# Window attention with values as the stationary operand, two heads side by side, and one attention stream for the later tiles

### What does this kernel compute?

```python
# q, k, v: (2, 8, 768, 64) float32; n_sink = 4, window = 128
scores = (1.0 / np.sqrt(D)) * np.matmul(q, k.transpose(0, 1, 3, 2))
keep = (pos[None, :] < n_sink) | ((rel >= 0) & (rel < window))   # rel = query - key
a = softmax(np.where(keep, scores, -1e9))
x = np.matmul(a, v)                          # heads joined: 1536 tokens x 512
h = x @ w_in                                 # 512 x 2048
g = np.where(h >= 1, h, np.where(h <= -1, 0, (h + 1) ** 2 / 4))
x = g @ w_out                                # 2048 x 512
y = (sigmoid(x @ w_gate) * (x @ w_val)) @ w_out2   # 512 x 1536, 1536 x 512
```

### What does the change do?

For tiles 1 and 2 the values of one key block and one head (128 x 64) are the stationary operand, and the probabilities of one or two query blocks (128 or 256 columns) move. The two heads of a pair go to the two column halves of the array. The result is channels by tokens, so `turn_x` falls away; the reciprocals of the row sums are widened to 128x512 on VectorE, transposed in four pieces, copied by ScalarE and multiplied in. Segments of the later tiles have at most two query blocks (tile 2 has two segments in place of one of four), the sinks are weighed block by block, eight buffers of transposed probabilities stand in place of three, and the gather of tile 0's sinks moves from VectorE to ScalarE. The attention of tiles 1 and 2 is one sorted list, so that tile 2's may begin before the first network has ended on tile 0; what is left of tile 1 is still issued there at once. The places of the steps in both lists are new numbers.

```diff
-EARLY, LATE, STAGES, GDEPTH, PTN, OUTS, VALUES, RAWS = 13, 18, 3, 3, 3, 4, 3, 3
+EARLY, LATE, STAGES, GDEPTH, PTN, OUTS, VALUES, RAWS = 13, 18, 3, 3, 8, 4, 3, 3
...
-                if mine:
-                    self.segments.append((t, b, mine))
+                size = max(len(mine), 1) if t == 0 else 2
+                self.segments += [(t, b, mine[n:n + size]) for n in range(0, len(mine), size)]
...
+    def products_of(self, j):
+        qbs = self.job(j)[4]
+        found = [(qbs[0] - 1, 0, P, self.place_of(j, 0) * P)] if qbs[0] > 0 else []
+        for n, qb in enumerate(qbs):
+            found.append((qb, (2 * n + 1) * P, (1 if qb == qbs[-1] else 2) * P, self.place_of(j, n) * P))
+        return found
...
-                if t + 1 < geo.nt:
-                    self.layout = {"S": [2], "T": [2], "O": [3], "X": [3], "up": [0, 1, 7] if t == 0 else [0, 1]}
-                    self.beside = self.attention(t + 1, pace=3.5, **BESIDE)
-                    self.begun = self.place
+                if t == 0:
+                    self.layout = {"S": [2], "T": [2], "O": [3], "X": [3], "up": [0, 1, 7]}
+                    begin = self.place
+                    for later in range(1, geo.nt):
+                        pace = PACES[f"tile{later}"]
+                        self.beside += [(begin + x[0],) + x[1:] + (later,) for x in self.attention(later, pace=pace, **BESIDE)]
+                        begin += pace * sum(geo.job(j)[2] == later for j, _ in geo.units)
+                    self.beside.sort(key=lambda a: (a[0], a[3], a[1]))
...
-                while self.beside:
+                while any(x[3] == t + 1 for x in self.beside):
                     self.beside.pop(0)[2]()
...
+            def weigh_both(s, t, b, pair):
+                jobs = [j for j in geo.jobs_of(t, pair % KC) if geo.jobs[j][0] == s]
+                o = bank[order.bank[("weigh", pair)]]
...
+                for m, products in enumerate(zip(*(geo.products_of(j) for j in jobs))):
+                    for j, (kb, c, columns, to) in zip(jobs, products):
+                        h, c = geo.jobs[j][1] % geo.per, geo.unit_no[(j, 0)] % PTN * 2 * P + c
+                        done = ten.matmul(o[h * HD:(h + 1) * HD, to:to + columns],
+                                          values[:, pair % VALUES, geo.value_place(t, b, kb), h * HD:(h + 1) * HD],
+                                          probT[:].rearrange("p a c -> p (a c)")[:, c:c + columns], start=first and m == 0,
+                                          stop=False, skip_group_check=True, tile_position=(0, h * HD))
+                done.then_inc(sem["s_pv"], sum(len(geo.job(j)[4]) for j in jobs))
...
+                    if t >= 1:
+                        weigh_both(s, t, b, pair)
+                        continue
...
-                        ten.matmul(o, pcut[:, pair % 2, :], vcut[:, pair % KC, 0:len(places) * P], start=False,
-                                   stop=True, skip_group_check=True).then_inc(sem["s_sinks_pv"], 1)
+                        for n, where in enumerate(places):
+                            done = ten.matmul(bank[order.bank[("weigh", pair)]][:, where * P:(where + 1) * P],
+                                              vcut[:, pair % 2, n * P:(n + 1) * P], pcut[:, pair % 2, :], start=False,
+                                              stop=n == len(places) - 1, skip_group_check=True)
+                        done.then_inc(sem["s_sinks_pv"], 1)
+                elif kind == "turn_inverse":
...
+                    for n in range(TB):
+                        done = ten.transpose(bk[:, n * P:(n + 1) * P], xtok[:, 0, n, :], identity[:])
+                    done.then_inc(sem["s_turned_x"], 1)
...
+                elif kind == "inverse":
...
+                    vec.reciprocal(xtok[:, 0, :, :].rearrange("p n (h d) -> p (n h) d", h=geo.per), rinv[:, i, :, :].rearrange(
+                        "p n h -> p (n h)").unsqueeze(2).to_broadcast([P, TB * geo.per, HD])).then_inc(sem["s_inverse"], 1)
+                elif kind == "norm" and at[0] >= KC:
...
+                    vec.tensor_tensor(x, bank[order.bank[("weigh", pair)]][:, :], x, ALU.mult).then_inc(sem["s_norm"], 1)
...
+                elif kind == "copy_inverse":
...
+                    sca.copy(xtok[:, 1, :, :].rearrange("p n c -> p (n c)"),
+                             bank[order.bank[("turn_inverse", pair)]][:, :]).then_inc(sem["s_inverseT"], 1)
```

More of the change, by code:

```diff
@@ L25 @@
 LAG = 2
[L27 to L31, removed]
+ALONE = dict(sum=3.1, scores=0, neg=0.5, exp=1.5, high_q=-0.5, high_k=0.2, low_q=0.5, low_k=0.5, load=1.3, gather=2.5, turn_sinks=2.2,
+             copy_sinks=3.2, weigh_sinks=4.3, turn=2.1, copy=2.7, weigh=3.7, norm=4.6, turn_x=6, high_x=6, low_x=7.1, values=5.1, sinks=2.1)
+BESIDE = dict(sum=2, scores=0, neg=-0.1, exp=1, high_q=-2.3, high_k=1.5, low_q=-2.65, low_k=0.55, load=6.2, gather=2, turn_sinks=5.8, copy_sinks=5.3,
+              weigh_sinks=9.5, turn=5.2, copy=4.3, weigh=6.6, norm=10.2, turn_x=10.1, high_x=9.8, low_x=10.7, values=10.6, sinks=9.9, cut_sinks=-3.2,
+              low_sinks=5.7, overlay=0.3, inverse=6, turn_inverse=7.9, copy_inverse=7.4)
 FIRST_STAGES, FIRST_CUTS = (8, 10, 12), (17, 21, 25, 29, 33)
 CUT_BESIDE, CUT_AFTER = 3, 2
+PACES = dict(tile1=3.5, tile2=3.5)
 LATER_ZEROS, LATER_SHARES = 13, 15
-PLACES_0 = dict(combine=1.8, high_g=3, low_g=5.4)
+PLACES_0 = dict(combine=3.2, high_g=4.2, low_g=6.4)
 PLACES_1 = dict(combine=0, high_g=3.6, low_g=6)
@@ L63, in __init__ @@
         self.maxq = max(len(s[2]) for s in self.segments)
-        self.maxv = max(sum(n for *_, n in self.values_of(t)) for t in range(self.nt))
+        self.maxv = max(sum(x[3] for x in self.values_of(t)) for t in range(self.nt))
         self.maxk = max(s[2][-1] - max(s[2][0] - 1, 0) + 1 for s in self.segments)
-        self.maxs = max(len(self.outside(s[2])) for s in self.segments)
+        self.maxs = max(len(self.sinks_of(pair)[1]) for pair in range(self.nt * self.kc))
     def job(self, j):
@@ L75, in values_of, with value_place @@
         found, place = [], 0
[L76 to L80, removed]
-        return found
+        for b in sorted({b for tt, b, _ in self.segments if tt == t}):
+            mine = [qb for tt, bb, qbs in self.segments if (tt, bb) == (t, b) for qb in qbs]
+            k0 = max(mine[0] - 1, 0)
+            found.append((b, k0, place, mine[-1] - k0 + 1))
+            place += mine[-1] - k0 + 1
+        return found
+    def value_place(self, t, b, kb):
+        place, = [p + kb - k0 for bb, k0, p, _ in self.values_of(t) if bb == b]
+        return place
     def jobs_of(self, t, kc):
@@ L109, in sinks_in @@
     def sinks_in(self, b):
-        return max(len(self.outside(s[2])) for s in self.segments if s[1] == b)
+        return max(sum(len(self.outside(qbs)) for tt, bb, qbs in self.segments if (tt, bb) == (t, b)) for t in range(self.nt))
     def sinks_of(self, pair):
         jobs = [j for j in self.jobs_of(*divmod(pair, self.kc)) if self.outside(self.job(j)[4])]
-        return jobs, [self.place_of(jobs[0], n) for n in self.outside(self.job(jobs[0])[4])]
+        return jobs, sorted({self.place_of(j, n) for j in jobs for n in self.outside(self.job(j)[4])})
+    def products_of(self, j):
[4 more added lines that the diff above has]
+        return found
     def overlaid(self, u):
@@ L273, in turn_sinks, with turn_inverse @@
         self.emptied[b] = ("s_sinksT", pair + 1)
+    def turn_inverse(self, pair):
+        self.emptied[self.take_bank("T", ("turn_inverse", pair))] = ("s_inverseT", pair - self.geo.kc + 1)
+        self.add("turn_inverse", pair)
     def turn_x(self, t, kc):
@@ L315, in attention @@
             place(at, "copy", u)
-            place(at, "weigh", action=lambda u=u: self.weigh(u))
+            if t == 0 or last and geo.jobs[j][1] % geo.per == geo.per - 1:
+                place(at, "weigh", action=lambda u=u: self.weigh(u))
             if last and j == geo.sinks_of(pair)[0][-1]:
@@ L322, in attention @@
                     place(at, "low_sinks", pair)
-                place(at, "weigh_sinks", pair)
+                if t == 0:
+                    place(at, "weigh_sinks", pair)
             if last and j == geo.jobs_of(t, kc)[-1]:
                 place(at, "sum", pair)
+                if t >= 1:
+                    place(at, "weigh_sinks", pair)
                 place(at, "norm", pair)
-                place(at, "turn_x", action=lambda kc=kc: self.turn_x(t, kc))
+                if t == 0:
+                    place(at, "turn_x", action=lambda kc=kc: self.turn_x(t, kc))
+                else:
+                    place(at, "inverse", pair)
+                    place(at, "turn_inverse", action=lambda pair=pair: self.turn_inverse(pair))
+                    place(at, "copy_inverse", pair)
                 place(at, "high_x", t, kc)
@@ L340, in tick @@
             self.due.pop(0)[1]()
-        while self.beside and self.beside[0][0] <= self.place - self.begun:
```

(97 more changed lines are left out.)

### What did one profiled run look like?

One profiled execution on the slowest core, in us unless ns is written; L12 is line 12 of the kernel. 1 busy time (PEld: TensorE's weight loads), 2 busy tenths in 40 slices (PEclk: granted clock), 3 DMA queues, 4 the chain that ended last, 5 costly groups with the idle time before them and its releaser, 6 DMA issues.

```text
span 687.0 us, 9190 instructions
## 1 busy us (share of the span) xinstructions
PE 668.2 (97%) x3218; PEld 544.7 (79%) x3219; DVE 261.0 (38%) x566; ACT 303.7 (44%) x699; POOL 282.1 (41%) x266
## 2 busy tenths in 40 slices
PE   8998999999899999999999999999999999999998
PEld 5787877787678788888887888888888888888886
DVE  5756455463556555554344231111211111211111
ACT  5877566665556565564455531112311122311122
POOL 5877456664545675364876720003310022300021
PEclk9999999999999999999999999999999999999999
DMA  5665142453313221233554520002320002300011
GB/s 136 178 175 138 50 128 75 123 162 89 110 54 85 72 78 62 62 107 108 141 165 124 153 62 0 1 1 61 99 70 1 1 15 62 126 28 1 0 31 62
DMA packets 66847, 54.90 MB, mean 80 GB/s; under 512 B 4656, under 2 KB 54192, under 8 KB 66800
## 3 DMA queue, kind: packets, MB, share of 16 engines
q1 hardware_dynamic: 66112, 53.91, 27.5%
q10 hardware_dynamic: 688, 0.39, 0.2%
HBM read 54.81 MB, written 3.15 MB: 84 GB/s over the span
## 4 chain that ended last, share of the span: by engine, by line
PE 85%; DVE 4%; ACT 3%; DMA 3%; issue 2%; POOL 2%; DVEq 0%; ACTq 0%
PE bank L623 25%; PE bank L625 24%; PE bank L624 24%; PE bank L679 4%; PE bank L646 2%; PE bank L661 2%; PE bank L647 1%; DMA weight_stage<-in_w_in 1%; DVE half_activated L877 1%; POOL weight_low_early L1142 1%; POOL weight_low_late L1142 1%; DMA weight_stage<-in_w_gate 1%; PE bank L715 1%; ACT weight_high_early L1027 1%; ACT half_activated L1034 1%
## 5 line engine op out<-in xcount | busy, mean ns | idle before, releaser
L1142 POOL TENSOR_TENSOR weight_low_early<-weight_stage,weight_high_early 128x512 fp32r<-128x512 f32 x122 | 160.1, 1319 | 295.3 <-ACT weight_high_early L1027 293.3
L887 DVE TENSOR_TENSOR g_full<-bank,half_activated 128x512 f32<-128x512 f32 x84 | 58.0, 691 | 246.4 <-PE bank L625 192.2
L623 PE MATMUL bank<-x_high,weight_high_early 128*128 128x512 f32 x324 | 130.7, 403 | 0.6 <-POOL weight_low_early L1142 0.6
L625 PE MATMUL bank<-x_high,weight_low_early 128*128 128x512 f32 x324 | 126.8, 391 | 0.0
L624 PE MATMUL bank<-x_low,weight_high_early 128*128 128x512 f32 x324 | 126.6, 391 | 0.0
L1045 ACT CAST g_high<-g_full 128x512 fp32r<-128x512 f32 x84 | 52.0, 619 | 103.7 <-DVE g_full L887 102.3
L1027 ACT CAST weight_high_early<-weight_stage 128x512 fp32r<-128x512 f32 x117 | 70.8, 616 | 41.5 <-PE bank L625 18.3
L892 DVE TENSOR_TENSOR g_low<-g_full,g_high 128x512 fp32r<-128x512 f32 x84 | 68.0, 810 | 44.6 <-ACT g_high L1045 44.5
L623 PE MATMUL bank<-g_high,weight_high_early 128*128 128x512 f32 x192 | 79.4, 414 | 0.0
L625 PE MATMUL bank<-g_high,weight_low_early 128*128 128x512 f32 x192 | 75.8, 395 | 0.0
L624 PE MATMUL bank<-g_low,weight_high_early 128*128 128x512 f32 x192 | 75.6, 394 | 0.0
(11 more groups left out here) (104 smaller groups left out, 1026.2 us busy)
## 6 DMA issues: line engine op xcount, KB each, us to landing
weight_stage<-in_w_mid SPq DMA_DIRECT2D x42, 256.0 KB, 2.7
weight_stage<-in_w_in SPq DMA_DIRECT2D x40, 256.0 KB, 2.8
weight_stage<-in_w_out SPq DMA_DIRECT2D x22, 256.0 KB, 2.7
weight_stage<-in_w_gate SPq DMA_DIRECT2D x18, 256.0 KB, 2.9
weight_stage<-in_w_val SPq DMA_DIRECT2D x18, 256.0 KB, 2.9
out<-out_stage SPq DMA_DIRECT2D x12, 256.0 KB, 2.1
k_raw<-in_kT SPq DMA_DIRECT2D x16, 165.0 KB, 3.1
q_raw<-in_qT SPq DMA_DIRECT2D x15, 128.0 KB, 3.3
```

Source lines behind the costliest of these rows:

```text
L623: ten.matmul(dst, lhs[0], rhs[0], start=first, stop=False)
L625: return ten.matmul(dst, lhs[1], rhs[0], start=False, stop=last)
L887: vec.tensor_tensor(gfull[:, i, :], bk[:, :], half[:, i, :], ALU.max if net == 0 else ALU.mult).then_inc(sem["s_full"], 1)
L1142: gps.tensor_tensor(slot_low[slot], wstage[:, n % STAGES, :], slot_high[slot].bitcast(F32), ALU.subtract).then_inc(sem["s_weight_low"], 1)
```

### How long did it take before?

| | before |
|---|---|
| median of the runs | 687.18 us |
| the profiled execution's own time | 688.69 us |
| its span in the profile | 687.0 us |
| granted TensorE clock, mean | 0.994 |
| TensorE (PE) busy | 668.2 us, 97% |
| VectorE (DVE) busy | 261.0 us, 38% |
| ScalarE (ACT) busy | 303.7 us, 44% |
| GpSimd (POOL) busy | 282.1 us, 41% |

### What did the forecast say?

The prediction took TensorE, 97% busy, to bound the kernel. From 687.2 us: weighing -14.2, sinks +1.3, border -3, delayed copies +2, sum 673.3; predicted 673 us, range 664 to 685.

### Faster or slower?

New time over old: 1.0169, so slower.

The changed kernel takes 700.06 us, the median of four runs (699.54 to 700.97), against 687.11 us before (four runs) in the same comparison. The ratio is 1.0169, with a 95% interval of 1.0138 to 1.0201: it is 1.7% slower. The profiled execution took 699.54 us, its span is 697.8 us.

The account below looks back on a forecast made before the run.

Parts of the forecast that it names:

- What bounds the kernel: TensorE, busy 97% of the span; taking work off it in tiles 1 and 2 shortens the run absent new waits.
- The charge of 2 us for the reciprocals: Eight widened reciprocals on VectorE, a few microseconds each, mostly in its idle time, delay copies by 2 us in all.
- The saving of 14.2 us on the weighing: Weighing of the values in tiles 1 and 2 on TensorE falls from 34.1 us to 19.9 us.
- That the heads run side by side on the halves: On TensorE's array halves, the two heads' weighing products overlap, taking 19.9 us instead of 39.8 us one after the other.
- The sinks, plus 1.3 us: On TensorE, 24 sink products of 128 columns replace 8, at most 4.0 us against 2.7 us.
- The border, minus 3 us: At the border of tiles 0 and 1, tile 2's stream beginning earlier takes back 3 us of TensorE idle and low clock.
- The way to the other side: No overlap of halves plus 5.7, sinks 1.3, VectorE waits 3, less the border's 3: about 694 us; slower had chance 0.10.

### Why was the prediction wrong?

The forecast was 673 us, faster by 14; measured were 700.06 us. The main cause is the widened reciprocal on VectorE. With the reciprocal taken on the 128x8 row sums and copied wide, and nothing else changed, the kernel took 686.64 us, 0.9955 of the time before (0.9934 to 0.9976), where the changed kernel stands at 1.0169 (1.0138 to 1.0201).

**What bounds the kernel: right, and incomplete.** TensorE was 97% busy and the change took work off it: by the starts of its instructions the attention's part fell by 6.4 us. But the forecast's own condition, "as long as no new wait appears", did not hold: idle time rose from 13.3 to 24.5 us.

**The charge of 2 us for the reciprocals: the step that failed.** It was said that a reciprocal of 64 times the elements takes "a few microseconds each, mostly in VectorE's idle time". The duration was right, 3.35 us each. The conclusion was not. VectorE's 38% busy is a mean over the run; between 60 and 330 us, where the change acts, it was 53% (143.3 of 270 us), and there VectorE is on the path of every unit of attention (reduction, split of the probabilities) and of every chunk of the network (limit, combine, low part). A piece of 3.35 us stops that whole queue. TensorE waited 10.8 us before the transposes of the reciprocals alone. Taken narrow, with 0.2 us for the reciprocal and 0.8 us for the copy, that wait fell to 0.6 us and all of TensorE's idle time from 24.5 to 11.6 us; the network's matmuls fell from 581.1 to 577.0 us, since none of them ran at the lower clock level any more. The price was 14.7 us (the difference of the two ratios times the time before), not 2. Adding the wide reciprocal to the old kernel, where TensorE reads nothing of it, made that one 2.7% slower (1.0267, 1.0217 to 1.0318): holding VectorE's queue is enough.

The Trainium skill says of this, in "VectorE: DVE Perf Modes" under "First, the fixed hardware budget", that the reciprocal is made of iterated divide operations with a repeat count of 8. It gives no time for one; the trace does: 3.35 us against 0.68 us for a multiplication of 128x512, and from 8 to 512 elements it grows by (3349 - 198) / 504 = 6.3 ns for each.

**The saving of 14.2 us on the weighing: right in direction, too large.** The forecast had 34.1 us before and 19.9 us after. Start to start the weighing of the two later tiles fell from 24.2 to 15.4 us, by 8.8. Both ends of the term were too long, for one reason: they came from the busy time of a group, in which the tail of a matmul that overlaps the next instruction of another kind is counted too. The starts give 101 ns for each of the 240 records of before, not the 142 of the busy time. The 166 ns for 128 columns came from the 32 transposes of before, 5.3 us busy; by their starts these take 3.5 us, 110 ns each.

**That the heads run side by side on the halves: right.** The records of the two heads start in pairs 6 to 8 ns apart, and a pair takes 109 ns for 128 columns, as long as one record alone. At that price 240 records, two at a time, are 13.1 us; the rest of the 15.4 us is some 0.15 us at the ends of each of the 16 groups of weighing products. The Trainium skill, "TensorEngine Tiling (Array Packing)", "Key Properties", says that different tiles can load and multiply in parallel, and gives up to 2 times under "Theoretical Speedup". The trace agrees, for these float32 products of 128 and 256 columns, with the whole factor of 2 inside a group.

**The sinks, plus 1.3 us: nearly right.** They took 2.0 us more.

**The border, minus 3 us: nearly right, covered by the waits.** With the narrow reciprocal, tile 2's attention begun at the border took 688.82 us against 686.64 us begun earlier, some 2 us.

**Not in the forecast:** the scores of the later tiles take 2 us more on TensorE than before, with the wide reciprocal and without it. With the narrow reciprocal the network's matmuls take 1.9 us more than before, though its trace shows a granted clock of 1.0 and that of before 0.994. Part of that stands where a network matmul is followed by a weighing: from its start to the weighing's are 0.33 us in the median, against 0.23 before. It was not tried why, for either.

**The way to the other side.** The forecast named a way to come out slower, with 694 us, but with the wrong weights: 5.7 us for halves that do not overlap, which did not come, and 3 us for VectorE's work held up by the reciprocals, which came with 14.7 us.

With the reciprocal narrow the change brings 0.45%, about 3 us: 8.8 us on the weighing and 1.7 us of idle time, given back in part by the sinks, the scores and the network. (Those pieces are from one trace of each kernel, whose spans lie 5.0 us apart.)

### What carries over to other kernels?

When a product is turned round, look at what its scale factors become: a per-row scalar turned into a per-column one has to be widened, and the division belongs before the widening, on the few values, with a plain copy behind it. An engine that is 40% busy on the mean has no room for a long instruction if short links of the chain that feeds the bounding engine stand behind it in its queue; ask what the instruction delays, not how much idle time its engine has. A saving on TensorE is to be read from the distances of starts, not from the busy time of a group, when other instructions overlap it.

### What did the runs show of the hardware?

- A reciprocal of 128x512 float32 on VectorE took 3.35 us, a copy of the same shape 0.81 us, a multiplication from a bank 0.68 us; a reciprocal of 128x8 took 0.2 us.
- Waits can cost a second time through the clock: after the window with 2.6 us of idle TensorE the granted clock was 0.66 on the mean of the next 5 us, and a network matmul took 0.43 us start to start there in place of 0.23. They do not always: with the narrow reciprocal TensorE was idle 3.5 us in the ten from 155 to 165 us, and the granted clock stayed at 1.00 in those and the five after them.
- Two float32 products on the column halves of the array ran side by side: their records started 6 to 8 ns apart, and the next pair followed 109 ns later for 128 columns, as after a record alone, and 216 ns later for 256. Issued one head after the other they still overlapped; the second head began 275 ns later in the groups of twelve records and 13 ns later in those of eight.
